# Attention and two expert layers on one core: one-tile experts run as a pipeline of their own, and the preparation of the first chunk is handed out differently

## The chip, the cores and the metric

The kernel runs on one core of one Trainium2 chip. The metric is the device time of one execution in microseconds; of several runs the median counts. The hardware profiler recorded one further execution, and all rows below come from it.

## What is computed

Three layers follow each other. The batch is 4, with 8 heads, a sequence of 576 and a head size of 64, so there are 2304 tokens of width 512.

```python
# 1: causal attention with a decay (cum = cumsum(log f))
scores = q @ k.T / 8 + cum[:, None] - cum[None, :]      # masked above the diagonal
x = softmax(scores) @ v                                  # then (2304, 512)
# 2: one dense layer, 512 -> 2048 -> 512
h = x @ w_in
g = where(h >= 1, h, where(h <= -1, 0, (h + 1) ** 2 / 4))
y = g @ w_out
# 3: eight experts, 512 -> 1024 -> 512, each token goes to one
expert_idx = argmax(normalised(y) @ normalised(expert_emb).T / tau)
for e in range(8):
    mask = expert_idx == e
    out[mask] = gate_w[mask, None] * (relu(y[mask] @ w1[e]) @ w2[e])
```

## The kernel before

**How the work is cut.** Every f32 product is made of three products of rounded halves: a value is split into a high part (rounded to fp32r) and a low part (the rest), and `three` issues high by high, high by low and low by high (lines 1290 to 1292). So every operand needs two elementwise operations before TensorE may read it.

**Attention** works through 16 pairs of heads. Each pair has nine steps; a position `(p, i)` in the code is step `i` of pair `p`. GpSimd splits q, k and v of the pairs ahead (lines 525 to 542), ScalarE takes exponentials and makes the high parts of the probabilities, VectorE masks, takes the row minima and makes the low parts. SyncE issues all loads and stores in one queue in the order of the code. During pairs 6, 8, 10 and 12 (`X_LOADED`) the four tiles of the first chunk of x are read back from DRAM by `load_x`; GpSimd adds and scales them a pair later (`combine_x`, lines 581 and 583), then ScalarE and VectorE split them (`split_x`, lines 742 and 950). There is one staging buffer `xst`, so `load_x(n)` waits until tile n-1 has been split (`xs_l`).

**The dense layer** works through 6 chunks of 384 tokens, each with 16 units `u`. A unit is 12 products up (`up_block`, from xh, xl, winh, winl) and, three units later, 12 products down (`down_block`, from gh, gl, wouth, woutl). Between them lies `hidden`: VectorE clips (line 955), ScalarE makes hpos and hsq (767, 769), VectorE adds them to g (958), ScalarE rounds g (777), VectorE takes the low part (960). Up of unit u waits until hpos of unit u-2 has been made (`up_read`). In the first chunk the weights are split along the way: ScalarE makes winh of unit u+2 and wouth of unit u after `hidden(u)` (lines 746, 750), GpSimd the low parts (587, 592), except that GpSimd makes both parts of the first two winh itself (line 604). Between these, GpSimd also combines the four x tiles of the second chunk, and the other two engines split them. The expert embeddings are normalised on VectorE and ScalarE and turned on TensorE at units 3 to 7 (lines 1055 to 1065, 999 to 1005, 823, 1419).

**The experts.** Expert 0 is run on all 18 tiles of 128 tokens in six groups of three (`DENSE`). VectorE then builds a table `tab` of the other experts with work: which tiles hold tokens of theirs, how many groups of three these make (`FULL`), and whether one more group holds single tiles (`ONE`). All engines read the table with register loads (`field`, a `value_load`) and walk it with `live_experts`: a loop over pairs of ranks, with branches (`only_if`) for each expert, for full groups and for a single tile. With these inputs two ranks are live and each has one single tile.

A single tile (`single`) is: 24 products of 512 columns up (two banks of 12), a relu into `hrow`, 8 transposes (line 1470), a rounding and a low part (858, 1191), 24 products down, the scaling by the gate (839) and a scattering DMA by GpSimd (670). Its x goes through a buffer of its own, `x1hl`, which SyncE fills in `load_single`, in its queue ahead of the 16 pieces of the next expert's weights (`load_weights`). GpSimd splits these pieces (635, 638), eight before and eight after it scatters the last dense group.

Of the kernel before, what the change touches and what calls it, by code (L numbers as in the profile page):

```python
# [15 lines left out]
P = 128  # L16
# [4 lines left out]
def attention_moe_kernel(nc, q, k, vk, f, w_in, w_out, expert_emb, tau, w1, w2, out):  # L21
# [23 lines left out]
    EXPERT, LIVE, GROUPS, FULL, BASE, BASE_FULL, USES, BASE_ONE, BASE_SPLIT, ONE, TILE = 0, 1, 2, 3, 4, 5, 6, 8, 9, 10, 11  # L45
    FIELDS = TILE + NT
    RANKS = E + 2
    TOTALS = RANKS * FIELDS
    DENSE = NCH
# [20 lines left out]
    primer_d = nc.dram_tensor("primer_d", (TT, P, 1), F32).ap()  # L70
# [29 lines left out]
    with ExitStack() as ctx:  # L100
# [11 lines left out]

        ident = sb("ident", [P, P], F32)
# [10 lines left out]
        below = sb("below", [E, E], F32)  # L124
        half = sb("half", [P, 1], F32)
# [11 lines left out]
        idx3 = sb("idx3", [P, TT], U32)  # L137
        rowidx = sb("rowidx", [P, E, NT], U32)
        tab = sb("tab", [1, TOTALS + 2], I32)
# [10 lines left out]
        x1hl = sb("x1hl", [P, 2, KD, P], F32R)  # L150
        sb("rest_of_xst", [P, 3 * CH - 2 * KD * P], F32)
# [69 lines left out]
        hrow = sb("hrow", [P, 2, 512], F32, ectx)  # L221
        ectx.close()

        x1h, x1l = x1hl[:, 0], x1hl[:, 1]
# [9 lines left out]
        slot_of = sb("slot_of", [E, NT + 1], F32, rctx)  # L234
        sel = sb("sel", [E, NT + 1, NT], F32, rctx)
# [22 lines left out]
        wi_h = sem("wi_h"); wi_l = sem("wi_l"); wo_h = sem("wo_h"); wo_l = sem("wo_l")  # L258
# [19 lines left out]
        x3_in = [sem(f"x3_in{n}") for n in range(2)]; x1_in = sem("x1_in")  # L278
        h1_ok = sem("h1_ok"); h1_turned = sem("h1_turned")
# [22 lines left out]
        def live_experts(engine, expert):  # L302

            with engine.Fori(0, E // 2) as k2:
                with only_if(engine, field(engine, 2 * k2, LIVE, 1) > 0):
                    for par in range(2):
                        expert(2 * k2 + par, 1 - par)

        def first_piece_of(engine, k):
            return CR + PIECES + PIECES * field(engine, k, BASE_SPLIT, E)  # L310

        def base_of(engine, k):
            return field(engine, k, BASE, E * NCH) + DENSE

        def base_full_of(engine, k):
            return field(engine, k, BASE_FULL, E * NCH) + DENSE

# [21 lines left out]
        def _(sp):  # L339
# [62 lines left out]
            for n in range(STEPS + TAIL):  # L402
# [25 lines left out]
            for n in range(KD, NCH * KD):  # L428
                load_x(n)
# [15 lines left out]
            def load_weights(k):  # L445
                with only_if(sp, field(sp, k, LIVE, 1) > 0):
                    number, splits = field(sp, k, EXPERT, E - 1), field(sp, k, BASE_SPLIT, E) + 1
                    for m in range(PIECES):
                        load_piece(m, number, splits)
# [20 lines left out]
            def load_full(k, s, n):  # L470
                with only_if(sp, n > s):
                    base = base_of(sp, k)
# [3 lines left out]
            def load_single(k, n):  # L476
                with only_if(sp, field(sp, k, GROUPS, NCH) > n):
                    base, tile = base_of(sp, k), field(sp, k, ONE, NT - 1)
                    sp.wait_ge(up3, KE * base + 1)
                    load_tile(x1h, x1l, tile, x1_in)  # L480
# [8 lines left out]
            sp.wait_ge(table_ok, 1)  # L489
            load_weights(0)  # L490
# [3 lines left out]
            def expert(k, par):  # L494
                with only_if(sp, field(sp, k, GROUPS, NCH) > 0):
                    n = field(sp, k, FULL, NCH)
                    load_full(k, 0, n)
                    load_full(k, 1, n)
                    load_single(k, n)
                load_weights(k + 1)  # L500
                with only_if(sp, field(sp, k, FULL, NCH) > 2):
                    n = field(sp, k, FULL, NCH)
                    for s in range(2, NCH):
                        load_full(k, s, n)

            live_experts(sp, expert)


        @block.gpsimd
        def _(pool):  # L510
# [48 lines left out]
            for tile, value in ((ones, 1.0), (half, 0.5), (minus, -1.0)):  # L559
# [10 lines left out]
            for tile, base, step, p_step, n in ((count_e, E, 1, 0, E), (count_t, int(SKIP), P, 1, NT),  # L570
                                                (count_k, 0, 1, 0, 32), (rise, TT - 1, TT, 0, NCH),
# [13 lines left out]
            def low_in(f_):  # L585
                pool.wait_ge(wi_h, f_ + 1)
# [15 lines left out]
            for f_ in range(2):  # L602
                pool.wait_ge(w_in_s, 16 * (f_ + 1))
                nc.gpsimd.tensor_scalar(winh[:, f_, :], wiraw[:, f_, :], 1.0, 1.0, ALU.mult, ALU.mult).then_inc(wi_h, 1)
                low_in(f_)
            for f_ in range(KF):
                if f_ + 2 < KF:
                    low_in(f_ + 2)
                low_out(f_)
                if f_ in (4, 7, 10, 12):  # L610
                    combine_x(KD + (4, 7, 10, 12).index(f_))

            for tt in range(TT):
                pool.dma_start(primer_d[tt], ones[:]).then_inc(stored[tt], 16)

# [916 lines left out]
```

## Time and profile before

| | |
|---|---|
| median of 3 runs | 928.69 us (928.43 to 928.92) |
| the profiled execution's own time | 926.97 us |
| its span, first to last instruction | 925.1 us |
| TensorE matmuls | 859.6 us busy, 93% of the span |
| VectorE, ScalarE, GpSimd | 412.0, 396.2, 365.1 us busy |
| chain that ended last | TensorE 80%, ScalarE 5%, VectorE 4%, GpSimd 3%, issue 3%, DMA 2% |

Between the first and the last instruction of the profile lie 925.1 us; 1.87 us of the run's own time lie outside. A busy TensorE is made of pipelined matmuls whose recorded durations overlap, so the distance from the start of one matmul to the start of the next is the better measure of its pace. An idle time in brackets behind a row is that of the row's engine just before it, with what ended it.

### The profile page before, as it was taken

Reading aid. Unit: us, or ns where it says so; the run is one execution under the profiler, and the core shown is the slowest. Engines: PE = TensorE matmul, PEld = TensorE weight load, DVE = VectorE, ACT = ScalarE, POOL = GpSimd, SP = SyncE. Lnnn points to the kernel's source line nnn. Section 1 sums busy time; section 2 is a strip of 40 time slices with the busy share of each in tenths; the row PEclk is TensorE's granted clock in tenths of the full one; section 3 lists DMA queues with packets and bytes.
Section 4 is the critical chain, followed back from the end, with each engine's and each line's share of the span. In section 5 each row is a group of like instructions: output and inputs, shape, how many; then the busy total and the mean of one; then the engine's idle time right before and its main releaser. Section 6 shows DMA issues by size and latency. Waiting matters only on the chain.

```text
span 925.1 us, 14540 instructions
## 1 busy us (share of the span) xinstructions
PE 859.6 (93%) x5138; PEld 810.8 (88%) x5139; DVE 412.0 (45%) x996; ACT 396.2 (43%) x908; POOL 365.1 (39%) x365
## 2 busy tenths in 40 slices
PE   4999999998898999999999999999999999999763
PEld 3888888887898999999999999999989889989542
DVE  3777878875554454444444444454342011101000
ACT  4777777775565434434534534433321112112011
POOL 7665667753576311111111201354202940100950
PEclk9999999999999999999999999999999999999777
DMA  5666787751111211211121032241242461202420
GB/s 175 189 201 204 230 249 233 232 172 29 51 52 52 79 42 52 71 51 52 52 69 52 19 101 72 80 148 46 83 135 72 145 176 57 65 24 72 146 64 3
DMA packets 66285, 94.72 MB, mean 102 GB/s; under 512 B 6598, under 2 KB 42438, under 8 KB 66192
## 3 DMA queue, kind: packets, MB, share of 16 engines
q1 hardware_dynamic: 58160, 79.43, 27.9%
q10 hardware_dynamic: 6336, 9.44, 2.9%
q0 software_dynamic: 1696, 4.72, 1.4%
q8 instruction: 45, 0.74, 0.3%
q14 instruction: 48, 0.39, 0.1%
HBM read 69.82 MB, written 24.27 MB: 102 GB/s over the span
## 4 chain that ended last, share of the span: by engine, by line
PE 80%; ACT 5%; DVE 4%; issue 3%; POOL 3%; DMA 2%; SPq 1%; POOLq 0%; ACTq 0%; DVEq 0%
PE psum L1290 20%; PE psum L1291 20%; PE psum L1292 20%; PE psum L1265 6%; PE psum L1224 6%; PE psum L1249 4%; PE psum L1230 1%; DVE ptl L929 1%; ACT pth L730 1%; DVE g L958 1%; ACT xo L736 1%; PE psum L1345 1%; PE psum L1344 1%; POOL e_h L635 1%; ACT hpos L767 1%
## 5 line engine op out<-in xcount | busy, mean ns | idle before, releaser
L1290 PE MATMUL psum<-xh,winh 128*128 128x384 f32 x384 | 132.8, 346 | 10.9 <-POOL winl L587 10.9
L1292 PE MATMUL psum<-xh,winl 128*128 128x384 f32 x384 | 131.4, 342 | 0.0
L1291 PE MATMUL psum<-xl,winh 128*128 128x384 f32 x384 | 131.3, 342 | 0.0
L1290 PE MATMUL psum<-gh,wouth 128*128 128x384 f32 x384 | 129.7, 338 | 0.0
L1291 PE MATMUL psum<-gl,wouth 128*128 128x384 f32 x384 | 129.5, 337 | 0.0
L1292 PE MATMUL psum<-gh,woutl 128*128 128x384 f32 x384 | 129.3, 337 | 0.0
L767 ACT ACTIVATE hpos<-psum,minus 128x384 f32<-128x384 f32 x96 | 55.9, 582 | 166.2 <-DVE hclip L955 165.8
L958 DVE TENSOR_TENSOR g<-hpos,hsq 128x384 f32<-128x384 f32 x96 | 63.0, 656 | 112.1 <-ACT hsq L769 112.1
L581 POOL TENSOR_TENSOR xst<-xst 128x384 f32<-128x384 f32 x24 | 25.4, 1057 | 185.7 <-DMA xst<-rinv_d 185.6
L721 ACT ACTIVATE pr<-pr,mmin 128x64 f32<-128x64 f32 (+2 forms) x144 | 81.6, 567 | 39.0 <-DVE mmin L913 39.0
L1071 DVE SCALAR_TENSOR_TENSOR hl<-psum,hh 128x384 fp32r<-128x384 f32 x48 | 26.8, 558 | 142.2 <-ACT hh L798 142.2
L929 DVE TENSOR_TENSOR ptl<-psum,pth 128x512 fp32r<-128x512 f32 (+2 forms) x128 | 69.1, 570 | 38.7 <-ACT pth L730 38.2
L1290 PEld LDWEIGHTS psum<-xh,winh 128*128 128x128 f32 x384 | 73.7, 192 | 13.1 <-POOL winl L587 13.1
L960 DVE TENSOR_TENSOR gl<-g,gh 128x384 fp32r<-128x384 f32 x96 | 57.9, 603 | 61.1 <-ACT gh L777 61.1
L777 ACT CAST gh<-g 128x384 fp32r<-128x384 f32 x96 | 49.4, 514 | 74.7 <-DVE g L958 74.7
L1292 PEld LDWEIGHTS psum<-xh,winl 128*128 128x128 f32 x384 | 74.3, 194 | 0.0
L913 DVE CUSTOM_DVE_ANT_0 pr<-psum,c 128x64 f32<-128x64 f32 (+2 forms) x144 | 67.8, 476 | 14.3 <-PE psum L1234 13.3
L1291 PEld LDWEIGHTS psum<-xl,winh 128*128 128x128 f32 x384 | 74.0, 193 | 0.0
L1290 PEld LDWEIGHTS psum<-gh,wouth 128*128 128x128 f32 x384 | 73.5, 192 | 0.0
L1291 PEld LDWEIGHTS psum<-gl,wouth 128*128 128x128 f32 x384 | 73.2, 191 | 0.0
L1292 PEld LDWEIGHTS psum<-gh,woutl 128*128 128x128 f32 x384 | 73.0, 190 | 0.0
L955 DVE TENSOR_SCALAR hclip<-psum 128x384 f32<-128x384 f32 x96 | 53.2, 554 | 43.0 <-PE psum L1292 42.8
(200 smaller groups left out, 1961.0 us busy)
## 6 DMA issues: line engine op xcount, KB each, us to landing
praw<-moe_w SPq DMA_DIRECT2D x48, 256.0 KB, 2.7
qraw<-q SPq DMA_DIRECT2D x16, 576.0 KB, 4.7
vraw<-vk SPq DMA_DIRECT2D x16, 320.0 KB, 3.0
kraw<-k SPq DMA_DIRECT2D x16, 288.0 KB, 4.4
c<-cum_d SPq DMA_DIRECT2D x32, 144.0 KB, 3.9
xa_d<-xo SPq DMA_DIRECT2D x16, 288.0 KB, 3.7
xb_d<-xo SPq DMA_DIRECT2D x16, 288.0 KB, 4.2
xst<-xa_d SPq DMA_DIRECT2D x24, 192.0 KB, 2.4
```

Of the source, the lines that this page charges most:

```text
L721: nc.scalar.activation(region, region, ACT.Exp, bias=mmin[:, p % 2, i:i + 1], scale=-1.0, accum_out=rsum[:, p % 2, i:i + 1]).then_inc(expe ...
L767: nc.scalar.activation(hpos[:], psum[:, UP[u % 2], 0:CH], ACT.Relu, bias=minus[:, 0:1]).then_inc(up_read, 1)
L913: nc.vector.tensor_tensor_reduce(out=out_at, in0=src, in1=c_at, scale=-SCALE, scalar=LARGE, op0=ALU.add, op1=ALU.min, accum_out=mmin[:, p ...
L929: nc.vector.tensor_tensor(stacked(ptl, k), of_bank(k), stacked(pth, k).bitcast(F32), ALU.subtract).then_inc(pt_l, 1)
L955: nc.vector.tensor_scalar(hclip[:], psum[:, UP[u % 2], 0:CH], -1.0, 1.0, ALU.max, ALU.min).then_inc(clipped, 1)
L958: nc.vector.tensor_tensor(g[:], hpos[:], hsq[:], ALU.add).then_inc(summed, 1)
L960: nc.vector.tensor_tensor(gl[:, u % NG, :], g[:], gh[:, u % NG, :].bitcast(F32), ALU.subtract).then_inc(g_l, 1)
L1224: nc.tensor.matmul(psum[:, bank, 0:w], q_[:, p % 2, i, :], k_[:, p % 2, 0:w], start=a == 0, stop=False)
L1265: x = nc.tensor.matmul(dst[:, (i - i0) * D:ni * D], vv[:, p % 2, b, h, :], src, start=n == 0, stop=n == len(todo) - 1)
L1290: nc.tensor.matmul(psum_at, ah, bh, start=start, stop=False)
L1291: nc.tensor.matmul(psum_at, ah, bl, start=False, stop=False)
L1292: return nc.tensor.matmul(psum_at, al, bh, start=False, stop=stop)
```

## The change

There are two parts. In the **experts**, the table is sorted anew: ranks first hold the experts with exactly one tile ("singles"), then those with full groups; an expert with two tiles now counts as one full group. Five totals are stored behind the table (`SINGLES`, `ALL_FULL`, `RARE`, `EVENS`, `ODDS`). The first two singles run in `first_two`, the up products of single j+1 issued ahead of the transposes and down products of single j, each with its own PSUM banks (`UP1`, `TURN1`, `ROW1`), row buffers and semaphores. Everything else stands in one block that is skipped if `RARE` is 0. The single tiles' x is loaded into the free half of xh and xl, the first two right after the fifth dense group's up products. In the **first chunk**, all eight x tiles of the first two chunks are now loaded in attention (pairs 6 to 13), GpSimd makes the first four winh (`POOL_HIGH`), ScalarE makes wouth of a unit ahead of winh of unit u+4, and the embedding steps of units 5, 6 and 7 stand at units 8, 12 and 13.

```diff
-    X_LOADED = tuple(BATCH + 2 + 2 * k for k in range(KD))
+    X_LOADED = tuple(BATCH + 2 + k for k in range(2 * KD))
+    POOL_HIGH = 4
     def split_at(c):
-        return (6, 9, 12, 14) if c == 0 else (4, 7, 10, 13)
+        return (4, 7, 10, 13) if c > 0 else ()
...
+        UP1, TURN1, ROW1 = ((0, 1), (5, 6)), (3, 4), (2, 7)
...
+        def singles_from(engine, j, singles, single):
+            with only_if(engine, singles > j):
+                single(j)
+                if j + 1 < E - 1:
+                    singles_from(engine, j + 1, singles, single)
+        def first_two(engine, singles, single):
+            with only_if(engine, singles > 0):
+                single(0)
+                with only_if(engine, singles > 1):
+                    single(1)
...
SyncE:
-                if p == BATCH + 2 and i == 0:
+                if p in (BATCH + 2, 2 * BATCH + 2) and i == 3:
                     for b in range(2):
-                        sp.wait_ge(x_out[b], 32 * (BATCH // 2))
-                        sp.wait_ge(r_out[b], 16 * (BATCH // 2))
-                if p in X_LOADED and i == 0:
+                        sp.wait_ge(x_out[b], 32 * ((p - 2) // 2))
+                        sp.wait_ge(r_out[b], 16 * ((p - 2) // 2))
+                if p in X_LOADED and i == 3:
                     load_x(X_LOADED.index(p))
...
+            def load_one(j):
+                if j < 2:
+                    sp.wait_ge(up3, KE * (DENSE - 1) + 1)
+                else:
+                    sp.wait_ge(up1, 2 * (j - 1))
+                at = slice(j % 2 * P, (j % 2 + 1) * P)
+                load_tile(xh[:, 0, :, at], xl[:, 0, :, at], field(sp, j, TILE, NT - 1), x1_in[j % 2])
+            def single(j):
+                with only_if(sp, singles > j + 1):
+                    load_one(j + 1)
+                load_weights(j + 1)
+            with only_if(sp, singles > 0):
+                load_one(0)
+            first_two(sp, singles, single)
...
GpSimd:
-            for f_ in range(2):
+            for f_ in range(POOL_HIGH):
                 pool.wait_ge(w_in_s, 16 * (f_ + 1))
-                nc.gpsimd.tensor_scalar(winh[:, f_, :], ...).then_inc(wi_h, 1)
+                nc.gpsimd.tensor_scalar(winh[:, f_, :], ...).then_inc(wi_hp, 1)
                 low_in(f_)
             for f_ in range(KF):
-                if f_ + 2 < KF:
-                    low_in(f_ + 2)
+                if f_ + POOL_HIGH < KF:
+                    low_in(f_ + POOL_HIGH)
                 low_out(f_)
-                if f_ in (4, 7, 10, 12):
-                    combine_x(KD + (4, 7, 10, 12).index(f_))
...
-            live_experts(pool, expert)
+            with only_if(pool, rare < 1):
+                first_two(pool, singles, scatter_one)
...
+            with only_if(pool, rare > 0):
+                singles_from(pool, 0, singles, single)
+                full_experts(pool, expert)
...
ScalarE:
                 if u < KF:
-                    if u + 2 < KF:
-                        high_in(u + 2)
                     if u == 0:
                         act.wait_ge(late_b, PAIRS)
                     high_out(u)
+                    if u + POOL_HIGH < KF:
+                        high_in(u + POOL_HIGH)
...
-                if u == 7:
+                if u == 13:
                     act.wait_ge(en_turned, 1)
...
VectorE:
-                elif u == 5:
+                elif u == 8:
                     step(nc.vector.reciprocal(tau_inv[:], tau_sb[:]))
...
-                if u in (3, 5, 7):
+                if u in (3, 8, 13):
                     embeddings(u)
...
TensorE:
-                if u == 6:
+                if u == 12:
                     pe.wait_ge(en_ok, 1)
...
+                if s == DENSE - 1:
+                    pe.wait_ge(table_ok, 1)
+                    singles = total(pe, SINGLES)
                 for tt in range(TT):
                     out_rows(tt, 0, s, CR, 1, hh, hl)
...
+            def up_one(j):
+                b = j % 2
+                pe.wait_ge(x1_in[b], 32 * (j // 2) + 32)
+                at = slice(b * P, (b + 1) * P)
+                for h in range(2):
...
+                    for m in range(KD):
+                        x = three(psum[:, UP1[b][h], :], xh[:, 0, m, at], xl[:, 0, m, at],
+                                  e_h[buffer_of(j)][:, KD * h + m, :], e_l[buffer_of(j)][:, KD * h + m, :],
+                                  m == 0, m == KD - 1)
+                    x.then_inc(up1, 1)
+            def single(j):
+                b = j % 2
+                with only_if(pe, singles > j + 1):
+                    up_one(j + 1)
...
+                for h in range(2):
+                    pe.wait_ge(h1_ok, 2 * j + h + 1)
+                    for n in range(4):
+                        x = nc.tensor.transpose(psum[:, TURN1[h], n * P:(n + 1) * P],
+                                                hrow[:, b, h, n * P:(n + 1) * P], ident[:])
+                    x.then_inc(h1_turned, 1)
+                for f_ in range(KE):
...
+                    x = three(psum[:, ROW1[b], :], h1h[:, f_, :], h1l[:, f_, :], ...)
+                x.then_inc(down1, 1)
+            with only_if(pe, singles > 0):
+                up_one(0)
+            first_two(pe, singles, single)
...
+            with only_if(pe, total(pe, RARE) > 0):
+                singles_from(pe, 2, singles, single)
...
+                full_experts(pe, expert)
```

The table's construction on VectorE changes with it: three steps and two copies go from `counts`, the rank takes two steps more, and seven small operations for the totals follow the one that signals `big_ok`.

## Rows read from the trace of the kernel before

**Rows 1.** Busy times by stage: length, then busy time and count of each engine.
```profile
218.90:302.50 83.60, 71.56 (x392) 68.94 (x391) 41.70 (x71) 46.15 (x89) 51.58 (x41) 0.96 0.15 44
302.50:368.60 66.10, 66.10 (x394) 66.10 (x393) 32.13 (x63) 28.73 (x57) 14.16 (x14) 1.00 0.19 60
...
870.80:877.00 6.20, 6.13 (x14) 4.78 (x15) 0.00 (x0) 0.60 (x1) 5.01 (x6) 0.50 0.47 170
```
**Rows 2.** Timeline of TensorE, first chunk: start, duration, instruction, idle before.
```profile
226.68 0.44 PE L1290 MATMUL psum<-xh,winh 128*128 128x384 f32 x1 [2.37 <-POOL winl L587]
...
245.40 0.56 PE L1290 MATMUL psum<-xh,winh 128*128 128x384 f32 x1 [1.87 <-POOL winl L587]
...
302.46 0.33 PE L1290 MATMUL psum<-xh,winh 128*128 128x384 f32 x1
```
**Rows 3.** Timeline of VectorE, first chunk.
```profile
239.51 1.19 DVE L1055 CUSTOM_DVE_ANT_0 ysq<-ysq 8x512 f32<-8x512 f32 x1 [1.90 <-DMA tau_sb<-moe_tau]
...
247.04 0.91 DVE L958 TENSOR_TENSOR g<-hpos,hsq 128x384 f32<-128x384 f32 x1 [2.49 <-ACT hsq L769]
...
249.16 0.15 DVE L1059 RECIPROCAL tau_inv<-tau_sb 128x1 f32<-128x1 f32 x1
...
252.47 0.54 DVE L955 TENSOR_SCALAR hclip<-psum 128x384 f32<-128x384 f32 x1
...
256.82 0.82 DVE L950 TENSOR_TENSOR xl<-xst,xh 128x384 fp32r<-128x384 f32 x1 [0.90 <-ACT xh L742]
...
275.91 1.34 DVE L958 TENSOR_TENSOR g<-hpos,hsq 128x384 f32<-128x384 f32 x1 [1.15 <-ACT hsq L769]
```
**Rows 4.** Timeline of GpSimd, first chunk.
```profile
225.36 1.27 POOL L587 TENSOR_TENSOR winl<-wiraw,winh 128x512 fp32r<-128x512 f32 x1 [9.05 <-ACT winh L746]
```
**Rows 5.** Timeline of GpSimd, three pairs of attention.
```profile
112.34 0.73 POOL L540 TENSOR_SCALAR vv<-vraw 128x640 fp32r<-128x640 f32 x1 [2.17 <-PE psum L1265]
...
125.02 0.72 POOL L540 TENSOR_SCALAR vv<-vraw 128x640 fp32r<-128x640 f32 x1 [4.54 <-PE psum L1265]
...
127.35 1.01 POOL L581 TENSOR_TENSOR xst<-xst 128x384 f32<-128x384 f32 x1
...
137.70 0.73 POOL L540 TENSOR_SCALAR vv<-vraw 128x640 fp32r<-128x640 f32 x1 [2.15 <-PE psum L1265]
```
**Rows 6.** Timeline of TensorE, the last 62 us.
```profile
864.03 0.39 PE L1292 MATMUL psum<-e_h,hl 128*128 128x512 f32 x1
...
870.87 0.79 PE L1290 MATMUL psum<-e_h,x1hl 128*128 128x512 f32 x1 [6.45 <-POOL e_l L638]
...
894.98 0.79 PE L1290 MATMUL psum<-e_h,x1hl 128*128 128x512 f32 x1 [7.77 <-DMA x1hl<-yl_d]
...
903.33 0.60 PE L1470 MATMUL psum<-ident,hrow 128*128 128x128 f32 x4
...
905.46 0.50 PE L1290 MATMUL psum<-e_h,hh 128*128 128x512 f32 x1 [0.62 <-DVE hl L1191]
...
910.80 0.39 PE L1292 MATMUL psum<-e_h,hl 128*128 128x512 f32 x1
```
**Rows 7.** Timeline of GpSimd, the last 71 us.
```profile
854.42 0.62 POOL L635 TENSOR_SCALAR e_h<-praw 128x512 fp32r<-128x512 f32 x1 [20.53 <-DMA praw<-moe_w]
...
889.31 1.26 POOL L638 TENSOR_TENSOR e_l<-praw,e_h 128x512 fp32r<-128x512 f32 x1
...
907.80 0.18 POOL L661 COPY idx<-rowidx 128x1 uint32 x1 [8.12 <-issue]
...
912.99 1.00 POOL L670 DMA_INDIRECT out<-rows_out,idx  x1 [5.01 <-ACT rows_out L839]
```
**Rows 8.** Timeline of SyncE's queue, the last 35 us.
```profile
890.58 0.40 SPq L454 DMA_DIRECT2D x1hl<-yh_d  x1
```
**Rows 9.** DMA queues and issues: packets, MB, share; count, median time to landing.
```profile
q14 instruction: 48, 0.39, 0.1%
...
out<-rows_out,idx POOLq DMA_INDIRECT x20, 2.8
```

More of the change, by code:

```diff
@@ L427, in _ @@
             sp.dma_start(tau_sb[:], tau.unsqueeze(0).to_broadcast([P, 1])).then_inc(emb_in, 16)
-            for n in range(KD, NCH * KD):
+            for n in range(2 * KD, NCH * KD):
                 load_x(n)
@@ L492, in _, with expert @@
                 load_dense(s)
[L494 to L499, printed above, removed]
-                load_weights(k + 1)
[L501 to L506, printed above, removed]
+            def single(j):
[5 more added lines that the diff above has]
+            first_two(sp, singles, single)
+            def expert(k, par, n, base):
+                load_full(k, 0, n, base)
+                load_full(k, 1, n, base)
+                load_weights(k + 1)
+                for s in range(2, NCH):
+                    load_full(k, s, n, base)
+            with only_if(sp, total(sp, RARE) > 0):
+                singles_from(sp, 2, singles, single)
+                with only_if(sp, singles > 0):
+                    sp.wait_ge(up1, 2 * singles)
+                    settle(sp, singles)
+                full_experts(sp, expert)
         @block.gpsimd
@@ L557, in _ @@
             split_qk(1)
-            for tile, value in ((ones, 1.0), (half, 0.5), (minus, -1.0)):
+            for tile, value in ((ones, 1.0), (half, 0.5), (minus, -1.0), (every, 1.0)):
                 nc.gpsimd.memset(tile[:], value)
@@ L701, in _ @@
[L701 to L706 removed]
+                scatter(0, s, dense_tiles(s))
+            ends = (up3, KE * DENSE + 1), (down3, TT * DENSE + 1)
+            split_weights(1, buffer_of(1), *ends, range(PIECES // 2))
@@ new lines, in _, with expert @@
+            scatter(0, DENSE - 1, dense_tiles(DENSE - 1))
+            split_weights(1, buffer_of(1), *ends, range(PIECES // 2, PIECES))
+            with only_if(pool, rare < 1):
+                first_two(pool, singles, scatter_one)
+            def single(j):
+                scatter_one(j)
+                split_weights(j + 2, buffer_of(j + 2), (up1, 2 * (j + 1)), (down1, j + 1), range(PIECES))
+            def expert(k, par, n, base):
+                number = field(pool, k, EXPERT, E - 1)
+                for s in range(NCH):
+                    with only_if(pool, n > s):
+                        scatter(number, base + s, [field(pool, k, TILE + TT * s + tt, NT - 1) for tt in range(TT)])
+                done = field(pool, k + 1, BASE, E * NCH) + DENSE
+                split_weights(k + 2, par, (up3, KE * done + 1), (down3, TT * done + 1), range(PIECES))
@@ new lines, in _, with expert @@
+            with only_if(act, singles > 0):
+                relu_row(0)
+            first_two(act, singles, single)
+            def expert(k, par, n, base):
+                for s in range(NCH):
+                    with only_if(act, n > s):
+                        full_group(base + s, [field(act, k, TILE + TT * s + tt, NT - 1) for tt in range(TT)])
+            with only_if(act, total(act, RARE) > 0):
+                singles_from(act, 2, singles, single)
+                full_experts(act, expert)
@@ L1495, in _ @@
-            live_experts(pe, expert)
+                for f_ in range(KE):
+                    pe.wait_ge(p_l, CR + PIECES * (j + 1) + 2 * KD + f_ + 1)
+                    if f_ % 4 == 0:
+                        pe.wait_ge(h1_l, 2 * j + f_ // 4 + 1)
+                    x = three(psum[:, ROW1[b], :], h1h[:, f_, :], h1l[:, f_, :], e_h[buffer_of(j)][:, 2 * KD + f_, :],
+                              e_l[buffer_of(j)][:, 2 * KD + f_, :], f_ == 0, f_ == KE - 1)
+                x.then_inc(down1, 1)
```

340 lines of the change are left out of this document (173 added, 167 removed).

## The prediction
> **What bounds the kernel now.** I read the busy times by stage first. From the second chunk on TensorE has no idle time: 394 matmuls take 66.1 us, whereas the stretch of the first chunk holds 392 in 83.6 us with 71.56 us busy, so 12.0 us are idle, and part of the rest ran at a lower clock [rows 1]. Two stages are therefore not bound by TensorE's work: the first chunk, and everything after the last dense group. The change touches these two.
>
> In the first chunk the timeline of TensorE shows waits for `winl`: 2.37 us before unit 2's up products, 1.87 us before unit 6's [rows 2]. GpSimd itself sat 9.05 us because ScalarE makes `winh` of unit 2 only after `hidden(0)` [rows 4]. VectorE has stalls of its own: for the embeddings' DMA until 239.51, 2.49 us behind ScalarE's table load for the square root, 3.3 us in the chain that normalises the embeddings (249.16 to 252.47), and about 1.7 us (0.90 idle, 0.82 work) for an x split [rows 3].
>
> At the end the timelines must be read side by side. TensorE's last dense product starts at 864.03 and the next matmul at 870.87, with everything it waits for long there (by the code its x and weights were ready a group earlier): the 6.8 us are its register loads and branches, whatever releaser is named [rows 6]. The second expert waits 7.77 us more, for x, whose load stands in SyncE's queue behind 16 weight pieces and a walk through the table and is issued at 890.58 [rows 6, 8]. GpSimd's part between the two scatters holds 8.12 us of control, and after the last scatter starts at 912.99 the span has 12.1 us left [rows 7].
>
> **The end, step by step.** The work on the path stays: four bundles of 24 products of 512 columns. The last bundle runs from 905.46 to 910.80, so one bundle is 5.34 x 24/23 = 5.6 us; I take 5.5 for a mix of neighbours [rows 6]. From the first transpose to the first down product 2.1 us pass (903.33 to 905.46) [rows 6].
>
> A control step I price from two gaps. TensorE's 6.8 us hold 7 register loads and 5 branches by the code: 0.57 each. GpSimd's 8.12 us hold about 9 loads and 10 branches: 0.43 each [rows 6, 7]. I take 0.5. The new order, from 864.0: table read now ahead of the last dense rows +0.7; one branch and entry +1.0; up(0) +5.5; branches +1.2; up(1) +5.5 (its x was loaded a group earlier, so no wait); leaving the branch +0.5 and transposes to down +2.1; down(0) +5.5; three branches +1.5; +2.1; down(1) +5.5. That is 31.1 us, so TensorE ends at 895.1 where it ended at 911.0 (910.80 + 0.2).
>
> Does GpSimd's splitting of the second expert's weights become the bound? Its 16 pieces run from 854.42 to 890.57, with the scatter in between, after 20.53 us without work, waiting for the DMA of the first piece [rows 7]. That DMA is now issued a whole group earlier, so the first split starts when the last dense up products end, at 847.8 (864.0 less three rows of 24 x 0.226), some 6 us earlier, and the last is done near 884.5. Down(1) needs it at 895. Without that earlier load it would end at 890.6, still in time.
>
> From TensorE's last product to the scatter 1.8 us pass (911.2 to 912.99), as before. The 12.1 us behind it contain, by the code, about 7 register loads and 7 branches on empty ranks (14 x 0.45 = 6.3 us, which hid the scatter's landing of 2.8 us [rows 9]) and a fixed rest. Now only some three branches remain, then the landing. The rest after the scatter starts is between 4 (landing and hardly more) and 9 us (as before less six steps at 0.5); I take 6.5, the middle. So the span would end at 895.1 + 1.8 + 6.5 = 903.4 instead of 925.1: **-21.7 us**. Bounds: control at 0.3 to 1.5 us a step for some seven new ones (-1.5 to +7), the rest +-2.5, and the clock. After the 6.5 us gap the granted clock was 0.50 from 870.8 to 877, its lower level of 1.2 GHz [rows 1]: 14 products in 6.2 us, against 0.232 us each. If the shorter gap does the same again, +3 us; if not, its absence is already in the 5.5.
>
> A rule speaks against this part. The rows show that instructions are fetched by a DMA queue of their own, 48 packets over the span [rows 9], but not what a jump pays for it. The Trainium skill ("Runtime: NRT & Kernel Launch", section "Instruction fetch mechanics") says that a taken branch whose target is outside the loaded window of instructions stalls until the target is fetched, and the change skips a very long block on each engine. No row here isolates this, and its price is left to the bound of 1.5 us a step. It is one form of the second case below.
>
> **The first chunk.** Position by position. Attention's last product leaves TensorE at 224.3 (226.68 - 2.37) and up(2) can follow at once, since GpSimd, which had two winh/winl done at 216.3 (225.36 - 9.05), has four done by 220.3 at 2.0 us each (as much as its weight pieces take, 16 in 36.2 us with a scatter between) [rows 2, 4, 7]. Ups 2 to 5 and downs 0 to 2 are 7 x 2.08 = 14.6 us of work, and up(6) needs hpos(4), behind the embeddings' DMA (239.51 + 1.19, clip 0.5, hpos 0.6) at 241.8. I do not expect that DMA earlier. So up(6) moves from 245.40 to 241.8: 3.6 us, and the gain of the early winh is capped by this wait [rows 2, 3]. From there to up(17) at 302.46 are 57.1 us for 11 units; at 66.1/384 = 0.172 us a product, 24 a unit, TensorE needs 45.6 [rows 1, 2]. What was lost there goes as follows: the four x splits and eight GpSimd additions move into attention; the 3.3 us chain moves from unit 5 to unit 8, behind the square root's wait instead of on top of it. Remaining: about 0.6 at up(7), 1.5 at up(11) for the chain, 0.3 for the turning, and 1.5 for VectorE, whose unit takes 3.4 us when undisturbed but up to 4.25 while GpSimd subtracts (g took 1.34 us at 275.91 and 0.91 at 247.04) [rows 3]. So up(17) starts at 241.8 + 45.6 + 3.9 = 291.3: **-11.2 us**. Bounds: 3 us, if VectorE needs 4.25 us in every unit, and 14, if only 1 us of the remainders is seen.
>
> **What moves into attention** I cost at nothing. The pair ahead of 125.02 has no x tile, the pairs on either side have one, and all are 12.68 us apart (112.34, 125.02, 137.70); GpSimd's two additions of 1.0 us came out of its idle time, 4.54 against 2.17 or 2.15 us [rows 5]. The cover is these 2.15 us in every pair. SyncE's `load_x(n)` now waits for the split of the tile before, one pair back; behind it in the queue stand the store of 1/sum, then k, q, v and x. The split falls within a microsecond of the load's turn, and q's load waits for ql some 2 us later anyhow.
>
> **The table.** The seven operations behind `big_ok` cost VectorE some 1.4 us at 0.2 each; its next low part has to wait for a unit of up products (12 x 0.172 = 2.1 us) anyway, and three steps and two copies are gone. SyncE's and GpSimd's additional register loads fall before a DMA wait and after the same event. Zero.
>
> **The sum.** -21.7 - 11.2 = -32.9, on a span of 925.1 and a time of 926.97 for that execution: 892.2 and 894.1. The median of the runs is 1.7 us above that execution, so 928.69 - 32.9 = 895.8; I say 896.
>
> **The rivals.** (a) The end gives less: steps at 1.5 us and the low clock, +7 +3 partly balanced by the rest; about 904. For it: both gaps show that control is dear, and the clock fell after 1.87 us at 245.40 (0.56 us a product) though not after 2.37 us at 226.68 [rows 2]; against it: fewer steps lie on the path. (b) The first chunk gives only 3 us, because VectorE's chain, not TensorE, becomes the bound: 904. For it: rows 3's g; against: g at 0.56 in half the units. Here the rule of the Trainium skill ("SBUF — State Buffer", "SBUF: two separate sides") that a VectorE operation with two SBUF inputs and a GpSimd operation lock each other out agrees with these rows. Both together: 912. (c) The other side: SyncE's queue. If `load_x`'s wait holds back k and q in all pairs 7 to 13, attention lengthens by seven times the delay. It decides from 32.9/7 = 4.7 us a pair; at 6 us a pair the time is 938. Against it: at least 2.15 us of idle GpSimd and two pairs of lead [rows 5]. (d) The change does not do what it says, because these inputs have ranks with full groups, so that the skipped block runs: then 917 with only the first chunk's gain. The trace shows two ranks with one x tile each, so hardly.
>
> **Chances.** Forecast, 889 to 901: 0.62. (a) 0.15, (b) 0.11, both or (d) 0.04, better than 889 0.05, (c) slower 0.02, no change within 0.2% 0.01. The range 888 to 907 leaves out both together, (c), and the far ends. 0.2%, about 1.9 us, is what a measurement can tell from no change; faster by more: 0.97.
>
> **What would show it.** Right: TensorE's first single product within 2.5 us of the last dense one; no x wait between the experts; first weight split of the last expert near the end of the last dense up products; under 9 us behind the last scatter; up(6) about 3.6 us and up(17) about 11 us earlier; vv of attention still 12.68 us apart. Wrong: gaps of over 2 us at each branch, an attention pair over 12.9 us, VectorE busy without a wait all through the first chunk.

## The result

The changed kernel takes 888.82 us (median of 4 runs, 887.77 to 890.05) against 928.56 us (927.2 to 928.92) for the kernel before: a ratio of 0.9575, 95% interval 0.956 to 0.9591. That is 39.7 us less. The forecast was 896, a range of 888 to 907; the time lies 0.8 us inside its fast end, and just below the stretch from 889 to 901 that had been given the chance of 0.62: better than 889 had 0.05. The profiled execution took 887.77 us with a span of 885.8.

The busy times by stage of the kernel after, the first chunk and then the stretch with both singles, in the form of [rows 1]:

```profile
217.48:290.20 72.72, 69.10 (x391) 67.25 (x390) 38.92 (x67) 43.47 (x83) 40.34 (x31) 0.98 0.07 17
```
```profile
851.90:878.50 26.60, 24.19 (x113) 19.54 (x111) 2.58 (x4) 5.70 (x10) 19.50 (x23) 1.00 0.26 82
```

The first chunk holds the same products in 72.7 us instead of 83.6, and at the end the granted clock is 1.00 where it was 0.50 ahead of the first single's relu [rows 1].

The timeline of TensorE of the kernel after, in the first chunk (the rows that answer to [rows 2]) and at the end ([rows 6]):

```profile
225.56 0.41 PE L1370 MATMUL psum<-xh,winh 128*128 128x384 f32 x1 [0.48 <-ACT hpos L829]
...
238.82 0.40 PE L1370 MATMUL psum<-xh,winh 128*128 128x384 f32 x1
...
244.15 0.41 PE L1370 MATMUL psum<-xh,winh 128*128 128x384 f32 x1 [0.94 <-ACT hpos L829]
...
263.02 0.41 PE L1370 MATMUL psum<-xh,winh 128*128 128x384 f32 x1 [1.99 <-ACT hpos L829]
...
290.22 0.33 PE L1370 MATMUL psum<-xh,winh 128*128 128x384 f32 x1
...
851.70 0.39 PE L1372 MATMUL psum<-e_h,hl 128*128 128x512 f32 x1
851.92 0.39 PE L1370 MATMUL psum<-e_h,xh 128*128 128x512 f32 x1
...
862.81 1.03 PE L1566 MATMUL psum<-ident,hrow 128*128 128x128 f32 x8
864.95 0.47 PE L1370 MATMUL psum<-e_h,h1h 128*128 128x512 f32 x1 [1.11 <-DVE h1l L1267]
...
870.52 1.03 PE L1566 MATMUL psum<-ident,hrow 128*128 128x128 f32 x8
872.85 0.47 PE L1370 MATMUL psum<-e_h,h1h 128*128 128x512 f32 x1 [1.30 <-DVE h1l L1267]
...
878.18 0.39 PE L1372 MATMUL psum<-e_h,h1l 128*128 128x512 f32 x1
```

The waits for `winl` are gone; the four that are left, 3.6 us in all, are for `hpos`, which hangs on VectorE. The longest, 1.99 us, stands ahead of unit 11's up products, and these run at a low granted clock: 0.54 of full speed, 3.72 us for 12 products that take 2.08 us elsewhere. The busy times of that stretch:

```profile
263.02:266.74 3.72, 3.72 (x13) 3.72 (x13) 1.58 (x3) 2.98 (x6) 1.05 (x1) 0.54 0.00 0
```

At the end the single's first product starts 0.22 us after the last dense one (851.70 to 851.92), where 6.84 us lay before, and up(0), up(1) (the up products of the first and the second single) and the transposes follow each other without a gap. Only the two waits for the low part of the turned hidden values (`h1l`) remain.

VectorE in the first chunk ([rows 3]), GpSimd in attention and at the end ([rows 5, 7]), each a timeline of the kernel after:

```profile
236.89 0.67 DVE L1126 CUSTOM_DVE_ANT_0 ysq<-ysq 8x512 f32<-8x512 f32 x1
...
244.54 0.56 DVE L1029 TENSOR_TENSOR g<-hpos,hsq 128x384 f32<-128x384 f32 x1 [2.50 <-ACT hsq L831]
...
251.74 1.48 DVE L1029 TENSOR_TENSOR g<-hpos,hsq 128x384 f32<-128x384 f32 x1 [1.15 <-ACT hsq L831]
...
258.15 0.15 DVE L1130 RECIPROCAL tau_inv<-tau_sb 128x1 f32<-128x1 f32 x1
...
261.73 0.54 DVE L1026 TENSOR_SCALAR hclip<-psum 128x384 f32<-128x384 f32 x1
```
```profile
835.82 0.62 POOL L679 TENSOR_SCALAR e_h<-praw 128x512 fp32r<-128x512 f32 x1 [14.26 <-PE psum L1372]
...
870.80 1.27 POOL L682 TENSOR_TENSOR e_l<-praw,e_h 128x512 fp32r<-128x512 f32 x1
...
880.26 1.00 POOL L729 DMA_INDIRECT out<-rows,idx  x1 [5.73 <-ACT rows L937]
```

GpSimd now starts the last expert's first piece on the end of the dense up products and no longer on a DMA, and is done at 872.1; down(1) starts at 872.85 and needs the last piece some 5 us later. 5.5 us lie behind the last scatter (880.26 to 885.8), where 12.1 did.

The spans of the two profiles differ by 39.3 us. From the clip of unit 0 to that of unit 17, 82.77 us became 71.95 (-10.8); from the last dense product to the end of the span, 61.1 became 34.1 (-27.0); and 1.4 us are in attention, before unit 0, which the section on the hardware takes up. The stages between are unchanged.

### The profile page after: what moved, and what is told of

It reads as the page before. It is cut to its first block, busy times and chain, and to the rows that moved or that the text cites. A ratio compares the mean times of both kernels' runs of the same rounds, so it can differ in the third digit from the quotient of the medians.

```text
span 885.8 us, 13981 instructions
## 1 busy us (share of the span) xinstructions
PE 849.2 (96%) x5138; PEld 803.8 (91%) x5139; DVE 413.8 (47%) x1001; ACT 395.0 (45%) x906; POOL 366.4 (41%) x370
## 4 chain that ended last, share of the span: by engine, by line
PE 88%; ACT 5%; DVE 4%; issue 1%; POOL 1%; DMA 0%; SPq 0%; ACTq 0%; POOLq 0%
PE psum L1370 23%; PE psum L1371 22%; PE psum L1372 22%; PE psum L1345 6%; PE psum L1304 6%; PE psum L1329 4%; PE psum L1310 1%; DVE ptl L1000 1%; ACT xo L798 1%; DVE g L1029 1%; ACT pth L792 1%; PE psum L1425 1%; PE psum L1424 1%; ACT pr L783 1%; ACT hpos L829 1%
## 5 line engine op out<-in xcount | busy, mean ns | idle before, releaser
L1029 DVE TENSOR_TENSOR g<-hpos,hsq 128x384 f32<-128x384 f32 x96 | 66.3, 690 | 112.0 <-ACT hsq L831 112.0
L984 DVE CUSTOM_DVE_ANT_0 pr<-psum,c 128x64 f32<-128x64 f32 (+2 forms) x144 | 68.1, 476 | 12.9 <-PE psum L1314 12.3
L1372 PEld LDWEIGHTS psum<-gh,woutl 128*128 128x128 f32 x384 | 72.2, 188 | 0.0
L1329 PE MATMUL psum<-ident,pr 128*128 128x128 f32 x400 | 61.7, 280 | 10.3 <-DVE ptl L1000 10.2
```

Source lines behind the costliest of these rows:

```text
L984: nc.vector.tensor_tensor_reduce(out=out_at, in0=src, in1=c_at, scale=-SCALE, scalar=LARGE, op0=ALU.add, op1=ALU.min, accum_out=mmin[:, p ...
L1029: nc.vector.tensor_tensor(g[:], hpos[:], hsq[:], ALU.add).then_inc(summed, 1)
L1329: x = nc.tensor.transpose(psum[:, PT[k % 2], at * P:(at + 1) * P], pr[:, at_tile(i) + b * P:at_tile(i) + (b + 1) * P], ident[:])
L1372: return nc.tensor.matmul(psum_at, al, bh, start=False, stop=stop)
```

## The experiments

"Stretch" is the time from VectorE's clip of unit 0 to that of unit 17 by the timeline, "end" the time from ScalarE's scaling of the last dense rows to the end of the span. Where a kernel has only one execution (every row below "first chunk only" but the last), these two are compared and not its time.

| kernel | time, us | stretch | end |
|---|---|---|---|
| before | 928.56 | 82.8 | 60.6 |
| after | 888.82 | 71.9 | 33.7 |
| end only | 901.34 (4 runs) | 82.8 | 33.6 |
| first chunk only | 915.77 (4 runs) | 71.4 | 60.0 |
| fixed loads and branches | 888.37 | 71.9 | 34.1 |
| loads at computed addresses | 889.34 | 71.9 | 35.1 |
| long jump and loop | 902.34 | 71.9 | 48.0 |
| x late | 904.33 | 72.7 | 48.5 |
| serial | 888.58 | 72.2 | 33.7 |
| four tiles in attention | 895.04 | 78.9 | 33.6 |
| embeddings early | 890.95 | 75.0 | 33.7 |
| two winh on GpSimd | 892.56 | 76.2 | 33.7 |
| embeddings late | 885.63 | 69.5 | 33.8 |
| pair and embeddings late | 882.22 (5 runs) | 69.5 | 30.8 |

Kernels with the same first chunk spread over 71.4 to 72.7 us of stretch, so differences under 1.5 us there say nothing.

### The two halves alone

The end alone is the kernel after with all of the first-chunk part put back; the first chunk alone is the kernel before with that part.

> The changed kernel with the whole first-chunk part put back (x tiles, winh, order on ScalarE, embeddings). Theory: the two parts are independent and everything between them is bound by TensorE, so the end alone gives the 27.0 us that the trace after shows from the last dense product to the end of the span (61.1 before, 34.1 after): a time near 901.5, and first-chunk stretch as before, 83.6 us. Rival: the end's gain depends on the earlier part (for instance through what lies in the queues when it starts); then the end stretch is not 34.1 us but up to the predicted 39.4 us, and the time 907.

> The kernel before with the first-chunk part alone. Theory: 10.8 us from the first chunk (clip of unit 0 to clip of unit 17: 82.8 us before, 72.0 after), so a time near 917.8; attention, which was 1.4 us shorter in the profile after, is not changed by the edit, its third pair merely fell differently. Rival: the edit does shorten attention, then 916.4 and the 1.4 us are seen again here and not in the kernel with the end alone.

Measured: 901.34 us (ratio to before 0.9716, interval 0.9673 to 0.9758) and 915.77 us (0.9874, 0.9831 to 0.9916). The kernel before took 926.66 us beside them, in 7 runs from 922.8 to 930.0. The stretch is 82.8 and 71.4, the end 33.6 and 60.0: each half gives its whole gain alone, and by these stretches the halves do not touch each other. By the times they give 25.3 and 10.9 us, together 36.2 and not 39.7; the kernel before spread over 7.2 us in those runs, so the difference is no sign of a bond between them. The expected 901.5 and 917.8 are 0.2 and 2.0 us off. Attention is 1.6 us shorter than before with the end alone, where nothing of attention was edited, so its 1.4 us are not the change's.

### What a control step costs on TensorE

```diff
+            for name in (EXPERT, LIVE, FULL, BASE, USES, TILE):
+                field(pe, 0, name, E * NCH)
             with only_if(pe, singles > 0):
                 up_one(0)
...
+                with nested(pe, singles > 0, 6 if j == 0 else 0):
                     (the transposes)
```

> The changed kernel with six register loads at fixed table addresses on TensorE ahead of the first single's up products, and six nested branches around the first single's transposes. The prediction priced any control step at 0.5 us; after showed no gap at all at either place. Theory: the sequencer runs ahead of the array and register loads are the dear part, branches nearly free: the six loads open a gap of 3 to 6 us, the six branches less than 0.5 us. Rival: steps cost alike, 0.5 us each, and only the few that were left hid behind the matmuls in flight: then both gaps are 2 to 3 us.

The second kernel has a first load whose value is part of the address of the six that follow, `field(pe, rank, name, ...)`, at the same place.

> The changed kernel with seven register loads on TensorE ahead of the first single's up products, six of them at an address that is computed from the first one's value, as the kernel before has them; and two loads at fixed addresses ahead of the first single's transposes. Theory: a load whose address comes from a register costs more, since it can't be issued before the other has come back; the seven give back the 6.8 us gap of before. Rival: all loads cost alike: seven give seven sixths of what six fixed ones give in the other kernel. The two fixed loads in the middle: under 1 us, mostly hidden.

TensorE's timeline, first the kernel with fixed loads and branches, then the one with computed addresses:

```profile
851.91 0.39 PE L1372 MATMUL psum<-e_h,hl 128*128 128x512 f32 x1
852.25 0.47 PE L1370 MATMUL psum<-e_h,xh 128*128 128x512 f32 x1
...
863.24 1.04 PE L1573 MATMUL psum<-ident,hrow 128*128 128x128 f32 x8
```
```profile
851.70 0.39 PE L1372 MATMUL psum<-e_h,hl 128*128 128x512 f32 x1
853.34 0.47 PE L1370 MATMUL psum<-e_h,xh 128*128 128x512 f32 x1 [1.25 <-issue]
```

Six fixed loads stretch the distance from 0.22 to 0.34 us, and six branches add nothing that shows. So my theory that fixed loads are dear fell, and so did the rival of 0.5 us a step. Seven loads, six of them at a computed address, make it 1.64 us: dearer, as expected, but a quarter of the 6.84 us before. Two fixed loads ahead of the transposes do not show either. So loads and branches of these kinds, behind a stream of matmuls, do not cost 6.8 us. (In these kernels no branch and no wait hangs on a value just loaded.)

```diff
+            with only_if(pe, singles > 5):
+                for s in range(2):
+                    full_group(1, DENSE + s, CR + PIECES, xh[:, s], xl[:, s])
             with only_if(pe, singles > 0):
                 up_one(0)
...
+                if j == 1:
+                    with pe.Fori(0, E // 2) as k2:
+                        field(pe, 2 * k2, LIVE, 1)
+                        with only_if(pe, singles > 5):
+                            full_group(0, DENSE, CR + PIECES, xh[:, 0], xl[:, 0])
```

> The changed kernel with jumps added on TensorE: ahead of the first single's up products over two whole dense groups (some 340 matmuls and as many weight loads that never run), ahead of its transposes over two units (24 matmuls), and ahead of the second single's transposes a loop of four rounds, each with a register load from a computed address and a jump over one whole group, as the loop over experts of before has them. Theory: what costs is a jump to instructions that have not been fetched: 1.5 to 3 us for the first, under 0.3 us for the short one, 4 to 10 us for the loop. Rival: the loop itself and its register loads are what costs: first jump under 0.5 us, only the loop shows, at 1 to 2 us a round.

TensorE's timeline of this kernel, at the long jump and at the loop:

```profile
851.91 0.39 PE L1372 MATMUL psum<-e_h,hl 128*128 128x512 f32 x1
852.79 0.47 PE L1370 MATMUL psum<-e_h,xh 128*128 128x512 f32 x1 [0.48 <-issue]
...
871.23 0.39 PE L1372 MATMUL psum<-e_h,h1l 128*128 128x512 f32 x1
883.31 1.96 PE L1574 MATMUL psum<-ident,hrow 128*128 128x128 f32 x8 [11.69 <-issue]
```

One jump over two whole groups costs 0.66 us more than no jump, not 1.5 to 3; the short one, over two units ahead of the first transposes, shows nothing. The loop of four rounds, each with one computed load and a jump over one group, opens 12.1 us: 3 us a round, more than the rival's 1 to 2. The Trainium skill ("Runtime: NRT & Kernel Launch", section "Instruction fetch mechanics") has a jump out of the fetched window wait for its target. That neither agrees nor disagrees with the single jump, since the trace does not show whether its target had been fetched. The instruction queues carried 5 packets in the loop's 12 us, four of them on one queue, as many as the loop has rounds; so fetches took place there, but the runs do not part the loop's way back from its load and its jump. What is shown is that a loop of short rounds with a long skipped body costs 3 us a round, and a straight line of tests next to nothing.

This does not yet explain the old gap of 6.84 us ahead of the first single. By the code TensorE enters the loop there, reads the table and jumps over the code for full groups, but ends no round, so the 3 us a round are not its price. By the two probes, computed loads (1.4 us) and the long jump (0.66) would make 2.1 of the 6.6 us that were won; where the other 4.5 lay, no run shows. One candidate that was not tried is a branch or a wait that hangs on the value just loaded, as the old walk has them.

### What the order of the second x load is worth

```diff
-                with only_if(sp, singles > j + 1):
-                    load_one(j + 1)
                 load_weights(j + 1)
+                with only_if(sp, singles > j + 1):
+                    load_one(j + 1)
```

> The changed kernel with the second single's x loaded behind its 16 weight pieces in SyncE's queue instead of ahead of them. Theory: the queue's order matters: the last piece was issued at 864.4, so x lands near 869, up(1) starts there instead of at 857.4, and as the first single's transposes and down products stand behind up(1) on TensorE, everything moves by some 11.5 us: a span near 897.3. Rival: the load's latency was hidden anyway, no change.

SyncE's queue and TensorE's timeline of this kernel:

```profile
867.41 0.39 SPq L484 DMA_DIRECT2D xh<-yh_d  x1
```
```profile
871.57 0.79 PE L1370 MATMUL psum<-e_h,xh 128*128 128x512 f32 x1 [12.46 <-DMA xl<-yl_d]
```

The end is 48.5 us, 14.8 more than after; 11.5 were expected. The load is issued at 867.4 and lands at 871.5, some 2.5 us later than I had assumed, and after the idle time the granted clock is 0.63 from 871 to 878, which makes up(1) take 7.8 us (871.57 to the transposes at 879.33) instead of 5.4. So this order is worth over half of the end's 27 us in the new arrangement, where a late x also holds up the first single; without the pipelining it was not tried.

### Pipelining alone

```diff
-                with only_if(pe, singles > j + 1):
-                    up_one(j + 1)
...
                 x.then_inc(down1, 1)
+                with only_if(pe, singles > j + 1):
+                    up_one(j + 1)
```

with ScalarE's relu of the second single moved behind the first's scaling in the same way.

> The changed kernel without the pipelining: up products of the second single come after the down products of the first, and its relu after the first's scaling. Theory: pipelining is the small part of the gain, as only the wait for the second half's relu (0.5 us in the profile before) comes back for each single, and the scaling of the first row ahead of the relu (0.7 us) at most delays it: +1 to +1.5 us, a span near 887. Rival: pipelining carries the gain: +5 us or more, by idle time at each handover and the lower clock after it.

The end is 33.7 us, as after; the span is 886.6. TensorE's timeline:

```profile
858.18 0.60 PE L1564 MATMUL psum<-ident,hrow 128*128 128x128 f32 x4
859.03 0.66 PE L1564 MATMUL psum<-ident,hrow 128*128 128x128 f32 x4 [0.25 <-ACT hrow L913]
860.32 0.47 PE L1370 MATMUL psum<-e_h,h1h 128*128 128x512 f32 x1 [0.64 <-DVE h1l L1267]
```

The pipelining, which the change is named for, gives nothing that can be measured. From the first transpose to the first down product 2.14 us pass in both kernels (858.18 to 860.32, 862.81 to 864.95). In the serial form the transposes wait 0.25 us for the relu and the products 0.64 us for the low part; in the pipelined form the transposes do not wait, but the products wait 1.11 us, since both form a closed chain over ScalarE and VectorE from the second half's transposes. The up products ahead of it cover nothing of that chain.

### The parts of the first chunk

Each kernel is the one after with one part put back: the second chunk's x tiles in the first chunk; the embedding steps at units 5 to 7; `POOL_HIGH = 2`.

> The changed kernel with only the first chunk's four x tiles in attention; the second chunk's four are again added on GpSimd and split on ScalarE and VectorE within the first chunk. From the clip of unit 0 to that of unit 17, 71.95 us after and 82.77 us before. Theory: this part carries most of the gain, since each tile costs VectorE 1.4 to 1.7 us and GpSimd 2.2 us while VectorE has no idle time: +5 to +7 us. Rival: TensorE hides it: under +2 us. Attention as long as after in both cases.

> The changed kernel with the embedding steps back at units 5, 6 and 7. Theory: VectorE works without a pause from unit 0 to unit 12, so the 3.6 us chain costs the same wherever it stands there, and moving it gained little: the stretch is 0 to +2 us longer. Rival, as the prediction had it: on top of the square root's wait it costs its full length: +3 us.

> The changed kernel with only two winh made by GpSimd, and ScalarE's winh two units ahead. Theory: up(2), up(3) and up(6) wait for winl again, which moved up(6) by 3.6 us in the prediction; as VectorE is the bound of these units, only a part arrives at unit 17: +1 to +3 us. Rival: nothing arrives, the wait for the embeddings' DMA and VectorE's chain cover it.

The stretches are 78.9, 75.0 and 76.2 us, so +6.9, +3.1 and +4.2. The x tiles carry most of it, as expected. For the embeddings the theory (0 to 2 us) fell and the size of its rival (3 us) came out. But the kernel moves the chain, the turning and the last part together, and its rows show another mechanism than the prediction's, which had the chain add to the square root's wait on VectorE. TensorE's timeline of the kernel with the embeddings early:

```profile
249.61 0.59 PE L1499 MATMUL psum<-ident,ysq 8*128 8x8 f32 x4 [6.39 <-DVE ysq L1133]
```

The turning at unit 6 stands in TensorE's order ahead of unit 7, and once TensorE no longer waits for `winl` it waits here, 6.39 us, and the granted clock behind it is 0.50 (249.6 to 251.8). The winh part gave more than 1 to 3 us: TensorE waited 6.5 us for `winl` in three places. The three together are 14.2 us, more than the 10.8 us of the whole: so the parts are not independent. The likely reading, which was not tested, is that each part put back uncovers waits that overlap with another's.

### Further than the change

```diff
-                if u in (3, 8, 13):
+                if u in (3, 13, 16):
...
-                if u == 4:
+                if u == 11:
                     act.wait_ge(esq_ok, 1)
...
+            def pair(_):
+                up_one(1, (0,))
+                pe.wait_ge(rows_ok, TT * (DENSE + 1))
+                turn_one(0)
+                up_one(1, (1,))
+                down_one(0, range(4))
+                pe.wait_ge(h1_l, 2)
+                turn_one(1)
+                down_one(0, range(4, KE))
+                down_one(1, range(KE))
```

TensorE's turning goes to unit 15, the last embedding step to 16. The kernel "embeddings late" has the first part alone, "pair and embeddings late" both, with two buffers each for h1h and h1l.

> The changed kernel with the square root at unit 11, the normalising chain at unit 13, turning and last part at 15 and 16, nothing else. Theory: it sits where VectorE has idle time: stretch from the clip of unit 0 to unit 17 shorter by 2 to 4 us. Rival: no slack there: unchanged, or longer by 1 us as TensorE now waits at unit 15.

> The changed kernel, taken further in two places. End: the first single's transposes stand between the two halves of the second's up products, the second's transposes in the middle of the first's down products, with two buffers each for the high and low parts. That should remove TensorE's two waits for the low part (1.11 and 1.30 us): -2.4 us. First chunk: the embeddings' square root moves to unit 11 and the normalising chain to unit 13, the turning to 15 and the last part to 16, where TensorE and not VectorE is the bound: -2 to -4 us of the 5 us that are still lost there. Together -5 us, a time near 884. Rival: VectorE had no slack there either, and the chain costs the same at unit 13: only the end's 2.4 us.

The first part shortens the stretch by 2.4 us in both kernels (69.5). TensorE's wait of 1.99 us ahead of up(11) is gone, its longest is now 0.5 us, and the granted clock of the stretch is 1.00. With both, TensorE's two waits of 1.11 and 1.30 us are gone too and the end is 30.8 us, 2.9 less. Its transposes in this kernel, without idle time ahead:

```profile
857.53 1.04 PE L1601 MATMUL psum<-ident,hrow 128*128 128x128 f32 x8
...
863.89 1.03 PE L1601 MATMUL psum<-ident,hrow 128*128 128x128 f32 x8
```

The time is 882.22 us (5 runs, 880.48 to 883.1), ratio to before 0.9507, interval 0.9481 to 0.9533, while the change alone is at 0.9575 (0.956 to 0.9591). It is the fastest version here. Placing the transposes inside other products is what a pipeline needed to do; issuing the up products early was not.

## Why the prediction was right

**The first chunk** was forecast at -11.2 us and gave -10.8. Its start was better than forecast and its later part worse. I had kept the wait for the embeddings' DMA at 239.51 and so up(6) at 241.8; the DMA landed before VectorE came to it (236.89, no wait), and up(6) started at 238.82. That is luck in part: in other executions with the same first chunk the wait is there, 1.44 us in the serial kernel, where up(6) started at 241.78. The stretch hardly gained by it: 71.95 us here, 72.25 there. From up(6) to up(17) 51.4 us passed (238.82 to 290.22) against my 49.5. The products alone need 45.8 (I had 45.6, though 264 at 0.172 are 45.4), so 5.6 us were lost where 3.9 were forecast: 1.2 at up(7) (forecast 0.6), 3.8 at up(11) (forecast 1.5), 0.5 at the turning (forecast 0.3), and next to nothing elsewhere (forecast 1.5, for VectorE's pace). The term that was too small is up(11), behind the chain at unit 8: TensorE stood idle 1.99 us, and then the granted clock of 0.54 took another 1.6 us, which the prediction had not counted in the first chunk. (It need not fall: in the serial kernel the wait at the same place is 1.95 us, and the granted clock behind it stays at 1.00, from 265.35 on.) VectorE was the engine that lagged there, without a wait for TensorE until unit 15 (0.15 us at 284.18): g took up to 1.49 us beside GpSimd, and the chain itself 3.6 us (258.15 to 261.73). This is rival (b) in a mild form, and moving the chain further to unit 13 took away the idle time and the low clock, another 2.4 us.

**Attention took the added x tiles at no cost.** The pairs remain 12.68 us apart in the kernel after as in [rows 5], all eight of them with a tile. Rival (c), SyncE's queue, did not come.

**The end** was forecast at -21.7 and gave -27.0. The step that was mis-sized is the price of control, 0.5 us a step, taken from gaps that held a loop and long skipped bodies. It priced two gaps by the number of their loads and branches, as if each step cost the same wherever it stands. The terms side by side: control 0.7 + 1.0 + 1.2 + 0.5 + 1.5 = 4.9 us forecast, next to nothing seen; four bundles 22.0 forecast, 22.0 seen; two times from transposes to down products 4.2 forecast, 4.5 seen (2.14 + 2.33); the way to the scatter 1.8 forecast, 1.9 seen; the rest behind it 6.5 forecast, 5.5 seen. By the probes, six loads and six branches in a straight line open no gap to speak of behind a stream of matmuls (0.12 us and none); what made the old gap of 6.84 us is shown for 2.1 us of it. The forecast's own bounds for the end reached down to -25.7 (control -1.5, the rest -2.5), so -27.0 lies outside them; the whole stayed inside its range by 0.8 us, because the first chunk brought no surplus of its own. Rival (a), that control would stay dear, had the sign wrong.

**Where the 27 us come from**: 6.6 from the gap ahead of the first single (6.84 to 0.22), 5.9 from two bundles that ran at the lower clock (8.44 and 8.35 us each before, 5.44 after), 7.9 from the gap between the experts (8.16 to about 0.2), 6.6 from behind the last scatter, by differences of [rows 6, 7] and the rows after. The cause of the first 6.6 is open for the most part, as said above. That the clock would stay up I had counted within the 5.5 us a bundle, and it did: the granted clock is 1.00. That the 6.6 us behind the last scatter are those of the walk over empty ranks is read from the code; no run isolates it. That GpSimd's splits do not become the bound was right as well, with 872.1 against a forecast of 884.5, which is 872.2 when the 12.3 us that were won earlier are taken off.

**The rest of the miss**: the profiles differ by 39.3 us and I forecast 32.9. Of the 6.4 us, 5.3 are the end, 1.4 attention, -0.4 the first chunk.

## What to carry to other kernels

Gaps that contain control flow should not be priced by counting steps: a loop with a long skipped body cost 3 us a round here, six register loads and six branches in a straight line almost nothing, so the common case is better off in straight code with the rare one in a block behind it. When several loads share one queue, put the one whose data is needed next ahead of the bulk, even if the bulk is started early. A chain that makes TensorE wait can cost twice, by the wait and by the lower clock after it: 2.15 and 1.6 us at up(11). And ask what a pipeline covers: up products issued early did nothing until the transposes were placed inside other products.

## What was not expected of the hardware

Attention was 1.4 us longer in the profile of before than in the one after, though the edit does not reach those pairs. The busy times from 20 to 27 us, first before and then after:

```profile
20.00:27.00 7.00, 5.45 (x37) 5.26 (x36) 3.72 (x12) 4.37 (x13) 6.76 (x17) 0.76 0.51 142
```
```profile
20.00:27.00 7.00, 5.23 (x47) 4.95 (x47) 4.93 (x16) 5.72 (x18) 6.77 (x19) 1.00 0.51 153
```

The granted clock was 0.76 there in one execution and 1.00 in the other, 37 matmuls against 47. The kernel with the end alone and the serial one show 1.00 too. The fall lies between 23.5 and 27 us, where the granted clock is 0.53, and TensorE had stood idle a little longer ahead of it, first before and then after:

```profile
21.93 0.27 PE L1224 MATMUL psum<-kh,qh 128*128 128x64 f32 x1 [1.55 <-issue]
```
```profile
21.80 0.27 PE L1304 MATMUL psum<-kh,qh 128*128 128x64 f32 x1 [1.11 <-issue]
```

With the end alone it is 0.67 us. Idle time alone does not decide it, as 2.37 us ahead of 226.68 in the kernel before lowered nothing (2.22 us for the 12 products behind it, the clock at 1.00). Why the clock falls in one execution and not in the next, no run here shows; where single profiles are compared, it can be worth over 1 us.
